# A recurrent state kept in PSUM and accumulated there by TensorE

**Profiler page.** How to read it: one execution, slowest core, us unless ns; L and a number is a source line. 1 busy time by engine, 2 the same in 40 slices (tenths; PEclk the granted TensorE clock), 3 DMA queues, 4 the chain that set the end, 5 groups by cost and what they waited for, 6 DMA issues and landing times.

```text
span 854.1 us, 28817 instructions
## 1 busy us (share of the span) xinstructions
PE 800.0 (94%) x12408; PEld 740.1 (87%) x12408; DVE 552.3 (65%) x1020; ACT 434.6 (51%) x827; POOL 331.6 (39%) x396
## 2 busy tenths in 40 slices
PE   2798989999999998999999999999998999999998
PEld 1677877777888877789999999999998999999997
DVE  5887978889888796568256256257456745637444
ACT  4776877887787774354243242253445324334231
POOL 8986979899876762051000000000021211222120
PEclk9999999999998997699999999999999999999999
DMA  8214112121121103010000000001500100100101
GB/s 302 64 34 139 55 46 62 38 66 59 43 66 35 56 23 124 2 57 1 1 1 1 0 0 0 1 14 52 213 1 1 56 1 1 56 1 1 56 1 57
DMA packets 21672, 38.12 MB, mean 45 GB/s; under 512 B 1840, under 2 KB 15664, under 8 KB 21552
## 3 DMA queue, kind: packets, MB, share of 16 engines
q1 hardware_dynamic: 21552, 36.35, 12.7%
HBM read 31.56 MB, written 4.72 MB: 42 GB/s over the span
## 4 chain that ended last, share of the span: by engine, by line
PE 80%; DVE 7%; issue 6%; ACT 5%; POOL 2%; DVEq 0%; ACTq 0%; POOLq 0%
PE dense_ps L1086 16%; PE dense_ps L1088 16%; PE dense_ps L1087 16%; PE t_ps L866 4%; PE t_ps L855 4%; PE front_ps L841 4%; PE front_ps L828 3%; PE side_ps L932 3%; PE t_ps L862 2%; PE side_ps L974 2%; PE extra_ps L986 1%; PE side_ps L941 1%; PE side_ps L917 1%; PE side_ps L957 1%; DVE rl_pair L714 1%
## 5 line engine op out<-in xcount | busy, mean ns | idle before, releaser
L1287 POOL TENSOR_TENSOR vn_f<-vn_f 128x384 f32<-128x384 f32 x24 | 24.5, 1021 | 388.4 <-ACT vn_f L1332 388.4
L1086 PE MATMUL dense_ps<-w_spatial_pair,vn_pair 128*128 128x384 f32 x336 | 112.3, 334 | 0.0
L1088 PE MATMUL dense_ps<-w_spatial_pair,vn_pair 128*128 128x384 f32 x336 | 112.3, 334 | 0.0
L1087 PE MATMUL dense_ps<-w_spatial_pair,vn_pair 128*128 128x384 f32 x336 | 112.2, 334 | 0.0
L1525 DVE TENSOR_TENSOR vn_pair<-vn_f,vn_pair 128x384 fp32r<-128x384 f32 x48 | 31.6, 661 | 58.7 <-ACT vn_pair L1294 58.7
L685 DVE STREAM_TRANSPOSE z<-t 128x512 f16<-128x512 f16 x96 | 66.5, 692 | 0.2 <-ACT t L479 0.2
L1086 PEld LDWEIGHTS dense_ps<-w_spatial_pair,vn_pair 128*128 128x128 f32 x336 | 63.1, 188 | 0.1
L1087 PEld LDWEIGHTS dense_ps<-w_spatial_pair,vn_pair 128*128 128x128 f32 x336 | 63.1, 188 | 0.0
L1088 PEld LDWEIGHTS dense_ps<-w_spatial_pair,vn_pair 128*128 128x128 f32 x336 | 63.1, 188 | 0.0
L866 PEld LDWEIGHTS t_ps<-w,z 64*64 64x64 f16 x1920 | 43.4, 116 | 19.6 <-issue 6.9
L855 PE MATMUL t_ps<-t,n_diag 128*128 128x64 f16 x960 | 54.2, 204 | 5.0 <-issue 2.5
(11 more groups left out here) (226 smaller groups left out, 2508.5 us busy)
## 6 DMA issues: line engine op xcount, KB each, us to landing
qT_in<-in_q SPq DMA_DIRECT2D x24, 256.0 KB, 4.0
k_in<-in_k SPq DMA_DIRECT2D x24, 192.0 KB, 3.4
v_in<-in_v SPq DMA_DIRECT2D x24, 192.0 KB, 2.4
outT<-g_f SPq DMA_DIRECT2D x6, 576.0 KB, 3.2
w_spatial_f<-in_w_spT SPq DMA_DIRECT2D x3, 768.0 KB, 7.2
w_in_f<-in_k SPq DMA_DIRECT2D x3, 576.0 KB, 5.6
x_f<-in_k SPq DMA_DIRECT2D x3, 576.0 KB, 7.8
w_in_f<-in_w_in SPq DMA_DIRECT2D x1, 1536.0 KB, 7.8
```

Source lines behind the costliest of these rows:

```text
L1086: mm(out, lhs(LO), rhs(HI), start=first, stop=False)
L1087: mm(out, lhs(HI), rhs(LO), start=False, stop=False)
L1088: return mm(out, lhs(HI), rhs(HI), start=False, stop=last)
```

**Old kernel.**

| what | value |
|---|---|
| median of 3 executions | 859.92 us (859.37 to 872.39) |
| profiled execution, its own time | 855.92 us |
| span of the profiled execution | 854.1 us |
| TensorE products busy | 800.0 us (94% of the span) |
| VectorE busy | 552.3 us (65%) |
| ScalarE busy | 434.6 us (51%) |
| GpSimd busy | 331.6 us (39%) |
| chain of work that ended last | TensorE 80%, VectorE 7%, issue 6%, ScalarE 5% |

**Reference program.**

```python
batch, n_heads, seq, head_dim = (4, 8, 768, 48)

def _attn_ref(q, k, v, beta) -> np.ndarray:
    B, H, S, D = q.shape
    k_n = k / (np.linalg.norm(k, axis=-1, keepdims=True) + 1e-06)
    state = np.zeros((B, H, D, D), dtype=np.float32)
    y = np.zeros_like(q)
    for t in range(S):
        kt, vt, bt = (k_n[:, :, t], v[:, :, t], beta[:, :, t, None])
        y[:, :, t] = np.einsum('bhd,bhde->bhe', q[:, :, t], state)
        v_old = np.einsum('bhde,bhd->bhe', state, kt)
        state = state + bt[:, :, :, None] * np.einsum('bhd,bhe->bhde', kt, vt - v_old)
    return y.astype(np.float32)

def reference(**kwargs):
...
    attn_out = _attn_ref(**attn_kwargs)
    B, H, S, D = attn_out.shape
    x = np.ascontiguousarray(attn_out.transpose(0, 2, 1, 3)).reshape(B, S, H * D)
    x = _moe_ref(x=x, **moe_kwargs)
    return _moe2_ref(x=x, **moe2_kwargs)
```

**Change tried.** The state of each pair stays in two PSUM banks of its own (state_ps, half of each bank for each pair) for the whole attention. TensorE accumulates on it: 48 products of 48 columns in three terms replace 16 products of 96 columns and 16 of 48 into the product banks. VectorE's two sums go. ScalarE makes the state's high part, and VectorE its rest, by reading PSUM. The two banks that the corner shift had are given up for this; the shift now runs as four products of 128 columns into free columns of the product banks, after VectorE has read the old keys' product from them, and the first level's product of a later unit stands ahead of it. The state product waits for the inputs' rest and the pair's earlier reads in place of the output sum; the old keys' product waits for the output sum in place of the state sum. The first dense values wait on other events, as the banks are dealt out anew.

```diff
@@ -202,9 +202,8 @@
         return keys_of[:, first:first + n] if first < KEPT else more_keys[:, first - KEPT:first - KEPT + n]
 
     front = m.ps("front_ps", [P, 512])
-    ta, za = [None, None], [None, None]
-    for i in range(2):
-        ta[i], za[i] = m.ps(f"t_ps{i}", [P, 512]), m.ps(f"z_ps{i}", [P, 512])
+    ta = [m.ps(f"t_ps{i}", [P, 512]) for i in range(2)]
+    sa = m.ps("state_ps", [P, 2, 512])
     extra = m.ps("extra_ps", [P, 512])
     side = m.ps("side_ps", [P, 2, 512])
 
@@ -271,8 +270,13 @@
     def slot(bank, r, n, wide):
         return side[r:r + C, bank, n * P:n * P + (2 * D if wide else D)]
 
-    def moved(u):
-        return za[u % 2][:, 0:H * C // 2].rearrange("p (h c) -> p h c", c=C // 2)
+    moved = side[:].rearrange("p b (n w) -> p b n w", w=P)[:, :, :, P - C // 2:P]
+
+    def total(u):
+        return sa[:, :, u % 2 * HP * D:(u % 2 + 1) * HP * D].rearrange("p i (n e) -> p i n e", e=D)
+
+    def part_of(a, x):
+        return a[:].rearrange("p (i n) x e -> p i n x e", i=2)[:, :, :, x, :]
 
     def turned(bank):
         return bank[:].bitcast(F16).rearrange("p (a n c) -> p a n c", a=2, c=P)
@@ -521,7 +525,7 @@
 
         def last_z(u):
             act.wait_ge(z_moved, u + 1)
-            copy(z[u % ZS][:, :, C // 2:C], moved(u)).then_inc(z_last, 1)
+            copy(z[u % ZS][:, :, C // 2:C], moved.rearrange("p b n w -> p (b n) w")).then_inc(z_last, 1)
 
         def z_rests(u):
             act.wait_ge(zl_prod, u + 1)
@@ -540,8 +544,8 @@
             copy(up[:, :, 0, :], pairs(0)).then_inc(u_high, 1)
 
         def s_highs(u):
-            act.wait_ge(s_sum, n_updates(u + 1))
-            copy(st[u % 2][1 - chunk_of(u) % 2][:, :, 0, :], sf[u % 2][:]).then_inc(s_high, 1)
+            act.wait_ge(s_prod, n_updates(u + 1))
+            copy(part_of(st[u % 2][1 - chunk_of(u) % 2], HI), total(u), 1.0 / UP).then_inc(s_high, 1)
 
         def y_copy(u):
             act.wait_ge(y_prod, u + 1)
@@ -718,21 +722,11 @@
             need(dve, y_prod, u)
             tt(up[:, :, 1, :], pairs(0), up[:, :, 0, :], ALU.subtract).then_inc(u_rest, 1)
 
-        def s_full(u):
-            to = sf[u % 2][:]
-            dve.wait_ge(s_prod, n_updates(u + 1))
-            if carries(u):
-                need(dve, s_rest, n_updates(u - 1))
-                stt(out=to, in0=pairs(0), scalar=1.0 / UP, in1=to, op0=ALU.mult, op1=ALU.add).then_inc(s_first, 1)
-            else:
-                nc.vector.tensor_scalar(to, pairs(0), 1.0 / UP, None, ALU.mult).then_inc(s_first, 1)
-            dve.wait_ge(s_first, n_updates(u + 1))
-            stt(out=to, in0=pairs(1), scalar=1.0 / UP, in1=to, op0=ALU.mult, op1=ALU.add).then_inc(s_sum, 1)
-
         def s_rests(u):
             dve.wait_ge(s_high, n_updates(u + 1))
             to = st[u % 2][1 - chunk_of(u) % 2]
-            tt(to[:, :, 1, :], sf[u % 2][:], to[:, :, 0, :], ALU.subtract).then_inc(s_rest, 1)
+            stt(out=part_of(to, LO), in0=total(u), scalar=1.0 / UP, in1=part_of(to, HI), op0=ALU.mult, op1=ALU.subtract)\
+                .then_inc(s_rest, 1)
 
         def y_full(u):
             dve.wait_ge(y_first, u + 1)
@@ -801,8 +795,6 @@
             if live(y):
                 level_z(y, 3)
                 level_w(y, 4)
-            if live(n) and updates(n):
-                s_full(n)
             if f == 0:
                 norm_sums(2)
                 norm_sums(3)
@@ -870,10 +862,14 @@
         def move_z(u):
             if u == 0:
                 pe.wait_ge(consts, 1)
+            pe.wait_ge(r_ready, u + 1)
+            need(pe, y_out, u)
             pe.wait_ge(corner_made, u + 1)
-            need(pe, z_last, u - 1)
-            mm(moved(u), lift[:], corner[:], start=True, stop=False, skip_group_check=True)
-            mm(moved(u), stay[:], z[u % ZS][:, :, C // 2:C], start=False, stop=True, skip_group_check=True).then_inc(z_moved, 1)
+            for b in (0, 1):
+                h = slice(HP * b, HP * b + HP)
+                mm(moved[:, b], lift[:], corner[:, h], start=True, stop=False, skip_group_check=True)
+                last = mm(moved[:, b], stay[:], z[u % ZS][:, h, C // 2:C], start=False, stop=True, skip_group_check=True)
+            last.then_inc(z_moved, 1)
 
         def newton(u):
             if u == 0:
@@ -901,10 +897,7 @@
             last.then_inc(zl_prod, 1)
 
         def side_free(u):
-            if u and updates(u - 1):
-                pe.wait_ge(s_sum, n_updates(u))
-            else:
-                need(pe, y_out, u)
+            need(pe, y_out, u)
 
         def old_keys(u):
             s = st[u % 2][chunk_of(u) % 2]
@@ -922,8 +915,6 @@
             last.then_inc(p_prod, 1)
 
         def solve(u):
-            if not carries(u):
-                side_free(u)
             pe.wait_ge(zl_ready, u + 1)
             pe.wait_ge(r_rest, u + 1)
             for h in range(H):
@@ -934,17 +925,15 @@
             last.then_inc(u_prod, 1)
 
         def state(u):
-            pe.wait_ge(y_out, u + 1)
-            for i, r in enumerate(SIDES):
+            pe.wait_ge(u_rest, u + 1)
+            need(pe, s_rest, n_updates(u))
+            for e, (part, x) in enumerate(((1, 0), (0, 1), (0, 0))):
                 for n in range(HP):
-                    for b in (0, 1):
-                        mm(slot(i, C * b, n, True), kbp[u % KB][r:r + C, 0, 2 * n + b, :],
-                           up[r:r + C, HP * b + n].rearrange("p x e -> p (x e)"),
-                           start=n == 0, stop=False, skip_group_check=True)
-                for n in range(HP):
-                    for b in (0, 1):
-                        last = mm(slot(i, C * b, n, False), kbp[u % KB][r:r + C, 1, 2 * n + b, :],
-                                  up[r:r + C, HP * b + n, 0], start=False, stop=True, skip_group_check=True)
+                    for i, b in ((0, 0), (1, 1), (0, 1), (1, 0)):
+                        r = SIDES[i]
+                        last = mm(total(u)[C * b:C * b + C, i, n], kbp[u % KB][r:r + C, part, 2 * n + b, :],
+                                  up[r:r + C, HP * b + n, x], start=u == e == n == 0, stop=e == 2,
+                                  skip_group_check=True)
             last.then_inc(s_prod, 1)
 
         def old_outputs(u):
@@ -999,10 +988,10 @@
                 newton(n)
             if n == NU - 1:
                 values(1)
+            if live(x):
+                level_w(x, 0)
             if live(n):
                 move_z(n)
-            if live(x):
-                level_w(x, 0)
             if live(y):
                 level_t(y, 2)
             if live(f):
@@ -1615,11 +1604,11 @@
                 if s == 0:
                     pe.wait_ge(att.na_masked, 2 * NU)
                     pe.wait_ge(att.win_rest, 2 * KX)
-                if s in (1, 3):
-                    u = NU - 2 + s // 2
+                if s in (1, 2):
+                    u = NU - 3 + s
                     pe.wait_ge(att.t_ready[u % 2], (u // 2 + 1) * NL)
-                if s in (2, 4):
-                    pe.wait_ge(att.z_last, NU - 2 + s // 2)
+                if s in (3, 4):
+                    pe.wait_ge(att.s_rest, n_updates(NU))
                 if s == NS - 1:
                     pe.wait_ge(att.x_out, NU)
                 pe.wait_ge(att.x0_rest, min(2 * s + 2, NCH))
```

More of the change, by code:

```diff
@@ L146 @@
     z_last: object
+    s_rest: object
     y_out: object
@@ L189, in attention @@
     rp, up = m.sb("rl_pair", [P, H, 2, D], F16), m.sb("ul_pair", [P, H, 2, D], F16)
-    sf = copies("state", 2, [P, 2 * HP, D])
     st = [copies(f"state_pair{p}", 2, [P, 2 * HP, 2, D], F16) for p in range(2)]
@@ L227, in attention @@
     u_prod, u_high, u_rest = m.sem("u_prod"), m.sem("u_high"), m.sem("u_rest")
-    s_prod, s_first, s_sum, s_high, s_rest = (m.sem(n) for n in ("s_prod", "s_first", "s_sum", "s_high", "s_rest"))
+    s_prod, s_high, s_rest = (m.sem(n) for n in ("s_prod", "s_high", "s_rest"))
     y_state, y_prod, y_first, y_out, x_prod, x_out = (m.sem(n) for n in ("y_state", "y_prod", "y_first", "y_out", "x_prod", "x_out"))
@@ L1047, in tensor @@
                 flip(g, 0)
-    return Attention(sync, gpsimd, scalar, vector, tensor, na_masked, s_prod, t_ready, z_last, y_out, x_out, x0_rest, win_rest)
+    return Attention(sync, gpsimd, scalar, vector, tensor, na_masked, s_prod, t_ready, z_last, s_rest, y_out, x_out, x0_rest, win_rest)
 class Bank:
```

**Effect.** Slower: a run takes 1.3% more time than it did.

| what | before | after |
|---|---|---|
| median, first comparison (6 runs each) | 861.42 us | 869.87 us |
| ratio, 95% interval | | 1.0132 [1.0094, 1.017] |
| median, repeated on another chip (29 and 6 runs) | 856.97 us | 868.31 us |
| ratio, 95% interval | | 1.0136 [1.0087, 1.0185] |
| profiled execution, its own time | 855.92 us | 869.73 us |

The change costs 1.3%, 8 to 11 us. VectorE did get lighter, by 16 us of busy time, and the kernel became slower.

What follows compares the result with a forecast made beforehand. TensorE was taken as the bound, busy 37.19 of 40 us between 200 and 240 us. The terms summed to (0.2 + 0.25 - 0.3) x 22 = +3 us on 859.9, so 863 us, range 849 to 874.

Steps and rivals of the forecast that it cites:

- The wait of the corner shift: On TensorE, the corner shift must wait until VectorE has read the product banks: about 0.25 us of new wait a unit.
- The form of the state product: On TensorE, 48 products of 48 columns take about 0.82 us, as in the solve, against 0.60 before: +0.2 us a unit.
- The waits given back: With VectorE lighter by its two sums, some of TensorE's short waits close: about 0.3 us a unit saved, an estimate.
- The strongest counter-case: VectorE, back to back for 9 us a unit, paces TensorE; half of its 1.1 us comes off: 851 us, no separate chance.

**Why the prediction was right, and where it was not.**

The change made the kernel slower by 1.3% (861.42 to 869.87 us, ratio 1.0132 [1.0094, 1.017]; again 856.97 to 868.31). The forecast was 863 us, within 2%, range 849 to 874. The verdict and the range held; the size, +3 us against +8 to +11, did not.

The main cause is twofold: a new wait of TensorE before the corner shift, and the state product's new form. The form costs 4 to 6 us, the wait about as much again. A kernel that has only these two, and still keeps its state in SBUF with one of VectorE's two sums, shows the same ratio as the change, 1.0135 [1.0081, 1.0189]; with the form alone it is 1.0068 [1.0036, 1.0099].

In the trace, TensorE stands idle from 50 to 378 us, most of the attention, for 9 to 10 us more than before (stretches of over 0.1 us: 22.8 us before, 31.7 and 32.8 us in two profiles of the change). Only 2 to 3 us of that are waits; the new wait weighs more than this, since part of it takes the place of the overlap that back-to-back products have. The other 7 us are stops within bursts, at products that wait for nothing. Their places are whole multiples of 256 instructions of TensorE's stream apart, and they add up to 17.8 us before and 24.8 and 25.1 us after.

- **The wait of the corner shift (predicted 0.25 us a unit, 5.5 us): right.** The shift was moved into the banks from which VectorE reads the old keys' product, and waits until it has. In the changed kernel the shift begins 0.06 us after VectorE's second subtraction, behind a gap of 0.18 us (medians of 24) between the modelled end of TensorE's last product and its start. In the kernel before with the same order of TensorE and no wait this difference is -0.16 us. Averaged over the 24 units, some of which do not wait, 0.24 us is lost each, 5.8 us in all (0.25 and 6.0 in the second profile). Form and wait together took 0.7%, or 5.7 us, more than the form alone. With the shift in another bank and no wait, the kernel took 4.4 us more than before where the change took 8.5 and 11.3 on other chips, though another wait of TensorE opened there. The same wait put alone into the kernel before cost 16.7 us (859.95 to 876.65), with a median gap of 0.75 us, because there VectorE still had its two sums; the order of TensorE alone cost nothing (856.97 to 856.66).
- **The form of the state product (predicted 0.2 us a unit, 4.4 us): right in size by luck, wrong in reason.** Alone, with one sum less, it took 864.0 us beside 859.95; the sum alone was worth nothing (ratio 0.9998 [0.997, 1.0027]), so the form costs 4 to 6 us. The reason given was that 48 products take as long as those of the solve. They don't: 0.64 us at full clock, against 0.68 for the 32 old ones. The cost stands elsewhere. The stops at the multiples of 256 instructions add up to 19.5 us (mean of four profiles) in kernels with the old form and 25.9 us (mean of nine) in those with the new one. And the mean clock of the form's twelve executions was 0.961 against 0.970. Leaving out 32 of the 48 products gave 14.3 us, 20 ns each, of which only about 6 us were the shorter burst. Why more products bring longer stops is open.
- **The waits given back (predicted 0.3 us a unit, 6.6 us): this step failed.** Leaving one of VectorE's sums out of the kernel before did not change the time. In its profile the stretch from the Newton step's first product to the solve did shorten, from 3.86 to 3.64 us (medians at full clock, without the stops), but the new wait takes it to 4.00 in the change. Putting both sums back into the change cost about 5 us, half of which is the new wait growing. The earlier end of VectorE's subtractions, measured at 0.54 us, had already been counted in the 0.25 us, so the relief was, as I read it, largely counted twice. Without this term the sum is (0.2 + 0.25) x 22 = 9.9 us, against 8.5 and 11.3 measured; as the 0.2 had a wrong reason, that agreement is in part luck too.
- **The strongest counter-case, VectorE pacing TensorE for 851 us: wrong.** VectorE was back to back for 8.5 us of the body looked at, but with the sums gone 0.80 us of their 1.1 turned into idle time in front of operations that wait for TensorE and ScalarE.

How much of the cost comes through the clock is not separated, but it goes with a good part of it. In the profiled execution the granted clock averaged 0.959 against 0.968, and TensorE spent 72 us of the 23 bodies at 1.2 GHz against 55 us; bodies wholly at 2.4 GHz were equally long, 12.77 and 12.79 us, but 13.1 us in a second profile of the change. Within one kernel a lower clock goes with a longer time: 864.32 us at 0.972, 873.1 at 0.957, or 0.6 us for each 0.001. At that rate the 0.009 by which the form's executions lay below those of the kernel before, on one chip, are 5 us, its whole cost, and the 0.010 of the wait's are 6 of its 16.7 us. These shares are estimates, and they may overlap with the idle time above. Whether the clock falls because of the new work or the new stops, or something else sets them all, no run shows. Work laid into the gap (eight products more a unit) made the kernel slower by about 6 us and did not raise the clock, so the theory that the idle gap lets the clock fall, and that the falls are what costs, is not borne out.

Also not tried: letting the shift run while VectorE reads other columns of the same bank. The Trainium skill, "PSUM — Partial Sum Buffer", section on bank collisions, says that two engines at one bank and the same 32 partitions at once raise an error even for different columns. No run here shows it.

**What to carry to other kernels.**

Before you remove an engine's work, ask what its next operations wait for: if that is the very engine that bounds the kernel, the relief becomes idle time (here 0.80 of 1.1 us a unit). A buffer given up is paid for where its user moves in: list every reader of the new place and compare its end with the point at which the bound engine arrives, and count that end once. On a TensorE that is busy for over 90% of the time, price many small products by an experiment with their number, since a burst of them can look no longer in the timeline and still cost. Here it was about 14 ns each for 16 more a unit at the same columns, 20 ns for 32 fewer, and 33 ns for eight more of 64 columns. Add up the idle time at products that wait for nothing, too: it can hold more of the cost than the waits do.

**What the runs showed of the hardware.**

- Small products can start 9.6 ns apart (48 of 64x48 over all four combinations of 64 rows and 64 columns: 0.64 us), against 16 ns over two combinations only (the solve: 0.94 us).
- TensorE stopped within bursts, at products that wait for nothing, only at whole multiples of 256 instructions of its stream (about 126 products with their weight loads). Over 0.1 us was lost at 26 of some 74 such places in the kernel before, 17.8 us together, and at 33 in the change, 24.8 us. The view calls this idle time "issue".
- Another wait shown as "issue" was one for VectorE: 0.81 us in the kernel with the wait alone, and TensorE went on 0.10 us after VectorE's end.
- An operation of VectorE with two inputs in SBUF, the right side's rest, took anything from 0.55 to 1.49 us within one kernel, the one before. In the changed kernel one took 1.27 us beside two of GpSimd that overlapped with it; the first two rows are from VectorE's timeline, the others from GpSimd's:

```profile
223.46 0.42 DVE L685 TENSOR_TENSOR w<-t_ps,ident_band_lower 128x256 f16<-128x256 f32 x1
224.26 1.27 DVE L718 TENSOR_TENSOR rl_pair<-rf,rl_pair 128x384 f16<-128x384 f32 x1 [0.39 <-ACT rl_pair L483]
```
```profile
223.96 1.16 POOL L379 TENSOR_TENSOR n_rest<-na,n_high_more 128x512 f16<-128x512 f32 x1
225.08 1.23 POOL L439 TENSOR_TENSOR kb_pair<-kb,kb_pair 128x384 f16<-128x384 f32 x1
```

The Trainium skill, "SBUF — State Buffer", section "Who interferes with whom", says that an operation of VectorE with two inputs in SBUF contends with one of GpSimd that reads SBUF. The trace is in line with it, no more: the operation took 1.27 us beside GpSimd's two, against 0.55 at best. No run here changed this overlap.
